# Input and output weights of a chunk handed over one by one

### Which function is being tuned?

```python
def _moe_ref(x, w_in, w_out, alpha):
    h = x @ w_in
    g = np.maximum(h, 0.0) + alpha * np.minimum(h, 0.0)
    return (g @ w_out).astype(np.float32)

def _moe2_ref(x, w_in, w_out, a, b):
    h = x @ w_in
    h2 = h * h
    h3 = h2 * h
    P = a[0] + a[1] * h + a[2] * h2 + a[3] * h3
    Q = 1.0 + np.abs(b[0]) * np.abs(h) + np.abs(b[1]) * h2
    g = P / (Q + 1e-06)
    return (g @ w_out).astype(np.float32)

def reference(**kwargs):
    ...
    attn_out = _attn_ref(**attn_kwargs)
    x = np.ascontiguousarray(attn_out.transpose(0, 2, 1, 3)).reshape(B * S, H * D)
    x = _moe_ref(x=x, **moe_kwargs)
    return _moe2_ref(x=x, **moe2_kwargs)
```

### What does the change do?

The two loads of a slot get a semaphore each, and so do the split input weight (`s_w_in`) and the completely split chunk (`s_w`). GpSimd waits for the input half, splits it, waits for the output half, splits that. SyncE refills the input half once the input weight before it in the slot is split, and the output half once that chunk is complete. In the second layer the input weight may be overwritten after the last `up` of the chunk, and the output weight after the last `down`. TensorE's `up` waits for the input weight from the fifth chunk on, and `down` waits for the whole chunk, which it did not before. The last chunk split early keeps its order.

```diff
--- before.py
+++ after.py
@@ -905,7 +905,10 @@
             acc = [mlp.enter_context(nc.psum_tensor(f"acc{n}", [P, NT], F32)) for n in range(4)]
 
             s_bias = sem("s_bias")
-            s_land = [sem(f"s_land{n}") for n in range(2)]
+            s_land_in = [sem(f"s_land_in{n}") for n in range(2)]
+            s_land_out = [sem(f"s_land_out{n}") for n in range(2)]
+            s_w_in = sem("s_w_in")
+            s_w_in_hi = sem("s_w_in_hi")
             s_up = sem("s_up")
             s_down = sem("s_down")
             s_full = sem("s_full")
@@ -968,9 +971,15 @@
                 def load(w_in, w_out, n, f):
 
                     slot, _ = landing(n)
-                    sp.wait_ge(s_w, n - 1 if n < FC else n)
-                    sp.dma_start(SLOTS[slot][0], w_in[:, f]).then_inc(s_land[slot], 16)
-                    sp.dma_start(SLOTS[slot][1], w_out[:, f]).then_inc(s_land[slot], 16)
+                    user = n - 2 if n < FC else n - 1
+                    if user < EARLY:
+                        sp.wait_ge(s_w, user + 1)
+                    else:
+                        sp.wait_ge(s_w_in, user - EARLY + 1)
+                    sp.dma_start(SLOTS[slot][0], w_in[:, f]).then_inc(s_land_in[slot], 16)
+                    if user >= EARLY:
+                        sp.wait_ge(s_w, user + 1)
+                    sp.dma_start(SLOTS[slot][1], w_out[:, f]).then_inc(s_land_out[slot], 16)
 
                 for u in range(2):
                     sp.sem_inc(s_out[u], 16)
@@ -996,31 +1005,44 @@
 
             @block.gpsimd
             def _(pool):
-                for n in range(EARLY - 1, 2 * FC):
+                pool.wait_ge(s_stage_in, 32 * EARLY)
+                last_early = EARLY - 1
+                for i in range(2):
+                    last = nc.gpsimd.tensor_scalar(weight(2 * i, last_early), SLOTS[0][i], 1.0, 0.0, ALU.mult, ALU.add)
+                last.then_inc(s_w_hi, 1)
+                pool.wait_ge(s_w_hi, EARLY)
+                for i in range(2):
+                    last = nc.gpsimd.tensor_tensor(weight(2 * i + 1, last_early), SLOTS[0][i], weight(2 * i, last_early),
+                                                   ALU.subtract)
+                last.then_inc(s_w, 1)
+                for n in range(EARLY, 2 * FC):
                     f = n % FC
-                    if n < EARLY:
-                        slot = 0
-                        pool.wait_ge(s_stage_in, 32 * EARLY)
-                    else:
-                        slot, filled = landing(n)
-                        pool.wait_ge(s_land[slot], 32 * filled)
+                    slot, filled = landing(n)
+                    pool.wait_ge(s_land_in[slot], 16 * filled)
                     if n >= FC:
 
+                        pool.wait_ge(s_up, chunk(0, TILES - 1, f) + 1)
+                    nc.gpsimd.tensor_scalar(weight(0, f), SLOTS[slot][0], 1.0, 0.0, ALU.mult, ALU.add).then_inc(s_w_in_hi, 1)
+                    pool.wait_ge(s_w_in_hi, n - EARLY + 1)
+                    nc.gpsimd.tensor_tensor(weight(1, f), SLOTS[slot][0], weight(0, f), ALU.subtract).then_inc(s_w_in, 1)
+                    pool.wait_ge(s_land_out[slot], 16 * filled)
+                    if n >= FC:
+
                         pool.wait_ge(s_down, chunk(0, TILES - 1, f) + 1 + 2)
-                    for i in range(2):
-                        last = nc.gpsimd.tensor_scalar(weight(2 * i, f), SLOTS[slot][i], 1.0, 0.0, ALU.mult, ALU.add)
-                    last.then_inc(s_w_hi, 1)
+                    nc.gpsimd.tensor_scalar(weight(2, f), SLOTS[slot][1], 1.0, 0.0, ALU.mult, ALU.add).then_inc(s_w_hi, 1)
                     pool.wait_ge(s_w_hi, n + 1)
-                    for i in range(2):
-                        last = nc.gpsimd.tensor_tensor(weight(2 * i + 1, f), SLOTS[slot][i], weight(2 * i, f), ALU.subtract)
-                    last.then_inc(s_w, 1)
+                    nc.gpsimd.tensor_tensor(weight(3, f), SLOTS[slot][1], weight(2, f), ALU.subtract).then_inc(s_w, 1)
 
             @block.tensor
             def _(pe):
                 def up(layer, t, f):
 
 
-                    pe.wait_ge(s_w, layer * FC + f + 1)
+                    n = layer * FC + f
+                    if n < EARLY:
+                        pe.wait_ge(s_w, n + 1)
+                    else:
+                        pe.wait_ge(s_w_in, n - EARLY + 1)
                     pe.wait_ge(s_hfree, chunk(layer, t, f) + 1)
                     if layer == 0 and f == 0 and isinstance(t, int) and t == 1:
                         pe.wait_ge(s_xlo, PAIRS)
@@ -1037,6 +1059,7 @@
                 def down(layer, t, f):
 
 
+                    pe.wait_ge(s_w, layer * FC + f + 1)
                     pe.wait_ge(s_glo, chunk(layer, t, f) + 1)
                     r = f % 2
                     w_hi, w_lo = weight(2, f), weight(3, f)
```

### What does the profiler show before the change?

How to read it: one execution, slowest core, us unless ns; L and a number is a source line. 1 busy time by engine, 2 the same in 40 slices (tenths; PEclk the granted TensorE clock), 3 DMA queues, 4 the chain that set the end, 5 groups by cost and what they waited for, 6 DMA issues and landing times.

```text
span 837.1 us, 11506 instructions
## 1 busy us (share of the span) xinstructions
PE 805.7 (96%) x3665; PEld 647.8 (77%) x3665; DVE 572.8 (68%) x886; ACT 417.6 (50%) x639; POOL 282.5 (34%) x365
## 2 busy tenths in 40 slices
PE   8889999999999799999999999998999999999996
PEld 5667878778877678888888888886788788887884
DVE  5578888878876455335433544469988888879885
ACT  1557778768778511112011201146666766667663
POOL 5356655755753699300000055446400000000000
PEclk9999999999999999999999999999999999999999
DMA  6456665665663243100000021221100100010001
GB/s 168 117 145 171 172 163 140 169 173 140 164 161 102 82 133 122 50 1 1 0 1 1 1 68 59 76 75 51 51 2 0 50 0 0 0 51 1 1 1 50
DMA packets 34408, 60.96 MB, mean 73 GB/s; under 512 B 10076, under 2 KB 12612, under 8 KB 34372
## 3 DMA queue, kind: packets, MB, share of 16 engines
q1 hardware_dynamic: 34372, 60.49, 26.1%
HBM read 29.51 MB, written 3.19 MB: 39 GB/s over the span
## 4 chain that ended last, share of the span: by engine, by line
PE 55%; DVE 6%; ACT 2%; issue 2%; DMA 1%; ACTq 0%; DVEq 0%
PE ps_h L1032 28%; PE acc L1050 27%; DVE work L1189 1%; DVE num L1193 1%; DVE num L1177 1%; DVE work L1183 1%; DVE den_q L1170 1%; DMA out<-stage 1%; ACT work L1107 1%; ACT work L1104 1%; DVE g_lo L1154 1%; DVE num L1173 0%; DVE x_lo L1202 0%; ACT g_hi L1084 0%; ACT work L1093 0%
## 5 line engine op out<-in xcount | busy, mean ns | idle before, releaser
L1084 ACT ACTIVATE g_hi<-num 128x512 fp32r<-128x512 f32 x96 | 60.9, 634 | 218.5 <-PE acc L1050 200.4
L1160 DVE TENSOR_SCALAR num<-ps_h,alpha_sb 128x512 f32<-128x512 f32 x48 | 36.1, 751 | 133.3 <-PE ps_h L1032 133.3
L812 DVE TENSOR_REDUCE row_max<-ps_a 128x1 f32<-128x384 f32 x192 | 98.0, 552 | 34.2 <-PE ps_a L444 33.1
L590 ACT ACTIVATE ps_s<-ps_s 128x768 f32<-128x768 f32 x96 | 76.6, 798 | 58.2 <-PE ps_s L487 57.8
L840 DVE TENSOR_TENSOR p_lo<-ps_s,p_hi 128x768 fp32r<-128x768 f32 x96 | 90.8, 947 | 11.1 <-ACT p_hi L597 9.8
L1154 DVE TENSOR_TENSOR g_lo<-num,g_hi 128x512 fp32r<-128x512 f32 x96 | 75.6, 788 | 8.2 <-ACT g_hi L1084 1.4
L597 ACT ACTIVATE p_hi<-ps_s 128x768 fp32r<-128x768 f32 x96 | 77.9, 811 | 3.3
L1032 PE MATMUL ps_h<-x_hi,w_late_in_hi 128*128 128x512 f32 (+1 forms) x288 | 78.9, 396 | 0.0
L1032 PE MATMUL ps_h<-x_hi,w_late_in_lo 128*128 128x512 f32 (+1 forms) x288 | 78.8, 396 | 0.0
L1032 PE MATMUL ps_h<-x_lo,w_late_in_hi 128*128 128x512 f32 (+1 forms) x288 | 78.8, 395 | 0.0
L1092 ACT ACTIVATE den_q<-ps_h,abs_b 128x512 f32<-128x512 f32 x48 | 33.1, 690 | 85.6 <-PE ps_h L1032 72.1
(11 more groups left out here) (133 smaller groups left out, 1732.7 us busy)
## 6 DMA issues: line engine op xcount, KB each, us to landing
stage<-in_w_in SPq DMA_DIRECT2D x26, 256.0 KB, 2.8
stage<-in_w_out SPq DMA_DIRECT2D x26, 256.0 KB, 3.1
raw<-in_qk SPq DMA_DIRECT2D x16, 384.0 KB, 3.2
q<-hi SPq DMA_DIRECT2D x32, 192.0 KB
k<-hi SPq DMA_DIRECT2D x32, 192.0 KB
v_raw<-in_v SPq DMA_DIRECT2D x16, 192.0 KB, 3.0
qa<-hi SPq DMA_DIRECT2D x16, 192.0 KB
ka<-hi SPq DMA_DIRECT2D x16, 192.0 KB
```

What stands on the lines that cost most here:

```text
L590: nc.scalar.activation(p32, p32, ACT.Exp, scale=float(D) ** -0.5).then_inc(s_exp, 1)
L812: dve.tensor_reduce(row_max[slot][:, i, c:c + 1], ps_a[:, i, 0:HALF], AX.X, ALU.max).then_inc(s_a_free, 1)
L1084: nc.scalar.activation(g_hi[f % 2][:], num[f % 4][:], ACT.Copy).then_inc(s_ghi, 1)
L1160: dve.tensor_scalar(num[f % 4][:], h, 0.0, alpha_sb[:, f:f + 1], ALU.min, ALU.mult).then_inc(s_step, 1)
```

### How fast was the old version?

| | before |
|---|---|
| median of 3 runs | 841.24 us (840.04 to 843.21) |
| the profiled execution's own time | 839.08 us |
| its span in the profile | 837.1 us |
| PE (TensorE matmul) busy | 805.7 us, 96% |
| PEld (weight load) busy | 647.8 us, 77% |
| DVE (VectorE) busy | 572.8 us, 68% |
| ACT (ScalarE) busy | 417.6 us, 50% |
| POOL (GpSimd) busy | 282.5 us, 34% |
| chain that ended last, `ps_h` L1032 and `acc` L1050 | 28% and 27% of the span |

### What happened to the run time?

The kernel now needs 0.57% less time.

The changed kernel takes 836.52 us (median of 7 runs, 834.27 to 839.61), the kernel before 841.63 us (7 runs, 840.04 to 845.15). The ratio, taken from all these runs and not from the two medians, is 0.9943, with a 95% interval of 0.9924 to 0.9961: about 5 us less, 0.4 to 0.8%.

What follows compares the result with a forecast made beforehand. TensorE was taken to bound the MLP part, with only the second layer's waits for VectorE to gain: 841.2 - 2.5 = 838.7 us, range 836.6 to 841.6 us.

Steps and rivals of the forecast that it cites:

- Faster weights remove nothing directly: MLP: TensorE bounds it at 5.55 us a chunk and never waits on weights, so faster loading and splitting saves nothing directly.
- The pace of the refill: Second layer's weight refill: a step falls from 7.96 to 5.7 us, ending near 570 us instead of about 602 us.
- VectorE is held up by GpSimd's work: Second layer up to 610 us: VectorE's instructions take 751 ns beside GpSimd, 573 ns once GpSimd is idle.
- 3.47 us idle, of which I leave about 1 us: TensorE's waits for VectorE's low part in three second-layer windows: 3.47 us, about 1 us of it staying, 2.5 us saved.
- The remainder: Second layer's first chunks: about 1 us of TensorE's wait stays, as they also carry the first layer's last outputs.
- faster by over 0.5%: Whole kernel: outcome given chance 0.15, beside 0.82 for within 0.5% and 0.03 for slower by over 0.5%.
- The way to the other side: Down groups: 96 added waits might cost TensorE some 40 ns each, 3.8 us in all, giving 842.5 us; counted as nothing.

### Why was the prediction right, and what it sized too small?

**The main cause.** The changed kernel is about 5 us faster (0.57%, interval 0.39 to 0.76%) because GpSimd now finishes splitting the second layer's weights before that layer loads VectorE fully. In the kernel before the two engines ran side by side for 38 us of that layer. VectorE's instructions with two tensors in SBUF took 1219 ns on average beside an instruction of GpSimd and 708 ns otherwise, and TensorE waited for VectorE's low parts. The stretch from the second layer's first `down` matmul to the end fell from 271.37 to 267.11 us, 4.26 us, and with the first layer's part of the change taken back it was still 267.06 us. With that part alone the kernel was as slow as before (ratio 0.9994, interval 0.9977 to 1.001).

**Faster weights remove nothing directly: right.** The prediction said that TensorE never waits for weights, and that only the time at which GpSimd works moves. With the new hand-over complete but the refill held back by five chunks, the stretch was 271.74 us and the gain gone. With the old hand-over and a second landing slot for twelve of the sixteen chunks, 2.29 us of it came without the change.

**The pace of the refill: right.** Forecast were 5.7 us a step and an end near 570 us instead of 602 us; it was 5.61 us and 567.3 us instead of 603.4 us. The 5.7 us were worked out from the landing of a half and its splitting (3.5 + 2.2 us). What set the step was TensorE's own 5.55 us: GpSimd's idle time in a step is now ended by a matmul (1.59 us), no longer by a DMA (3.58 us).

**VectorE is held up by GpSimd's work: right, and now shown apart from the loads.** The prediction compared only averages, 751 and 573 ns, which mix different instructions and come out too low, since instructions across a window's edge are counted whole and their records overlap. Extra copies and subtractions on GpSimd, with no load at all, lengthened the last stretch to 275.11 us; GpSimd was busy for 51.8 us of the 66 us looked at. With memsets in their place, 45.1 us in the same window, it was 267.13 us. By groups of like instructions, VectorE's with two tensors in SBUF went from means of 685 to 752 ns up to 834 to 1187 ns under that reading work. Those with one of the two in PSUM stayed at 674 to 742 ns wherever they were looked at. The loads do not do it: while they ran and GpSimd was idle, the kernel before had its 708 ns.

**The size: too small.** The term was "3.47 us idle, of which I leave about 1 us", 2.5 us in all. The remainder was right in size: with the refill left out altogether the stretch is 266.31 us, so 0.80 us stays. Its reason, that the first chunks also carry the last outputs of the first layer, does not hold by itself: without a refill they carry them too, and TensorE waits for nothing between 560 and 620 us. At least 0.47 us of the 0.80 us came from GpSimd's last splits, for with the input weight split three chunks earlier the stretch was 266.64 us. What was mis-sized is the 3.47 us. The whole overlap cost 5.06 us. PE's busy time in the windows hides part of each pause, as matmul records overlap; from the busy time of the weight loads, 27.90 us in a stretch where it is 32.36 us without a refill, the loss comes out at 5.5 us, a little too much. With 5.06 us in place of 3.47 us the sum would have been 841.2 - 5.06 + 0.8 = 836.9 us. The measured 836.5 us lies 0.1 us under the low end of the range, 836.6 us. And "faster by over 0.5%" was given 0.15, while the measured 0.57% has that bound inside its interval.

**The way to the other side: it did not come.** The prediction's danger was 40 ns for each of 96 added waits in front of the `down` groups. With the wait added to the kernel before and nothing else, the first layer's stretch was 266.44 us (266.48 before) and the last 271.40 us (271.37 before).

**What the single profiles can't tell.** The two spans differ by 3.1 us, but that is a sum of 4.26 us gained in the last stretch, 1.57 us gained up to the first `down` (1.5 us of it is clock: the first eight matmuls took 3.38 us before, and the next eight 1.84 us), and 2.85 us lost before it in unchanged code. What makes the start of the MLP fall between 286.7 and 291.4 us in kernels that are the same up to there was not tried.

**Open.** The loss is not a plain function of the overlap's length. With the new hand-over in the first layer alone, and with the new one in both but the refill held back, the refill ends at the same place, 35 us into the second layer, and the losses against the changed kernel are 3.0 and 4.6 us. The first of these has the refill of the kernel before and still loses 1.3 us less. With the input weight ahead and the loads in the wrong order, all of the loss fell into the first 15 us of the layer, although the refill ran on to 30 us. Which of VectorE's instructions meet which of GpSimd's would have to be set by hand to tell why; that was not done.

### What carries over to other kernels?

An engine off the critical path can still cost time by when it works: look for instructions of a full engine that have a longer mean in one stretch than in another, sort them by where their inputs lie, and move the other engine's reading work out of that stretch. Where one issuing engine feeds two interleaved streams, put each load ahead of any load that waits for a later step: exchanging two issues moved a step from 7.8 us back to TensorE's 5.55 us. And do not take the loss of a TensorE-bound stretch from the gaps between matmul records, which gave 3.47 us for 5.06 us. The weight loads' busy time against a full stretch gave 5.5 us; the lag of like matmul groups between the traces of two kernels, 4.91 us, was the closest.

### What did the runs show of the hardware that was not expected?

The two engines hold each other up in both directions. GpSimd's copy went from 624 to 1019 ns and its subtraction from 1298 to 1622 ns, while the means of VectorE's groups with two tensors in SBUF rose by up to 384 ns beside copies alone and by some 80 to 500 ns beside copies and subtractions. A memset of the same size took 527 ns and held up nothing.

TensorE's granted clock at the start of the MLP differs between profiles of like kernels. These windows begin 0.3 and 0.45 us after TensorE starts again, which follows 3.1 us without work; the kernel before, with its matmuls beginning at 286.70 us, then the changed one, with 289.55 us:

```profile
287.00:290.00 3.00, 3.00 (x8) 2.32 (x8) 0.55 (x2) 0.62 (x1) 2.92 (x3) 0.53 0.58 170
```
```profile
290.00:293.00 3.00, 3.00 (x15) 2.47 (x14) 0.98 (x3) 0.50 (x1) 2.92 (x3) 1.00 0.60 178
```

The first has 8 matmuls in 3 us at a clock of 0.53, close to the lower level of 1.2 GHz; the second 15 at 1.00, the level of 2.4 GHz. That is worth 1.5 us, and over the profiles of all kernels here the stretch up to the first `down` matmul took between 10.97 and 12.97 us. The same happened in one kernel within the second layer, after a pause of 2.25 us, and cost about 1.6 us more than the pause. It need not happen: with the late refill TensorE waited 3.0 us once, and the granted clock of that stretch stayed 1.00. So the price of a pause is the pause, and in some profiles a stretch at half clock behind it. The first layer's stretch, by contrast, took 266.36 us in one profile of the changed kernel and 266.69 us in the other, the last one 267.11 and 267.14 us. So two of the largest terms in the comparison of two profiles, the start of the MLP and the clock behind it, vary without the change too: the second profile of the changed kernel had 291.40 us and 12.97 us there, the first 289.55 and 10.98 us.
